# Silu evaluated on ScalarE, and another order for the tail of the first two batches

## What was changed

ScalarE computes Silu of the gate in one instruction and releases the gate's bank itself; VectorE's product of the sigmoid and the gate is gone. In the first duo, VectorE splits three weight pieces between the levels and three behind the two sums `add_y`, where it had split seven between and behind the levels; the second duo now has twelve pieces and not eleven. ScalarE writes the six high pieces at other slots. Both own terms come first and both sums follow; TensorE forms both sums of values back to back, in two banks, ahead of the transposed keys; the state update of both batches moves behind the transposition of the tokens, into the second duo. GpSimd forms its products of r, k and u between the levels 2 to 5 and not at the end of the levels.

```diff
--- before.py
+++ after.py
@@ -187,7 +187,6 @@
         x_lo_done = sem("x_lo_done")
         gate_full = sem("gate_full")
         val_full = sem("val_full")
-        sig_done = sem("sig_done")
         gate_used = sem("gate_used")
         val_used = sem("val_used")
         h_hi_done = sem("h_hi_done")
@@ -291,8 +290,9 @@
                                wo[1][:, c:c + OPC, :].rearrange("p a n -> p (a n)"),
                                o_w1[c * P:(c + OPC) * P, :].rearrange("(a p) n -> p a n", p=P), None))
                 needed["out", c] = len(pieces)
-        EARLY_SLOTS = [3, 5, 7, 9, 11, 13, 14]
-        EARLY = len(EARLY_SLOTS)
+        HI_SLOTS = [3, 4, 5, 10, 11, 11]
+        LO_SLOTS = [3, 5, 7]
+        EARLY = len(HI_SLOTS)
 
 
         x1s2 = x1s[:, :, :].rearrange("p a n -> p (a n)")
@@ -341,17 +341,22 @@
         def nothing(i):
             pass
 
-        def run_tile_0(duo_steps, first_duo_slot, begin, part, end):
+        def run_tile_0(duo_steps, first_duo_slot, begin, late, part, end):
 
             def second_duo_slot(i):
-                if i == 0:
-                    begin(0)
                 part(0, 2 * i)
                 part(0, 2 * i + 1)
+                if i == 0:
+                    late(0)
 
             duo_steps(0, 0, first_duo_slot)
+            begin(0)
             duo_steps(0, 1, second_duo_slot)
             end(0)
+
+        def first_duo(a, duo):
+
+            return first_tile(a) and duo == 0
 
         def run_tile(a, duo_steps, part, end):
 
...
@@ -513,7 +522,8 @@
             def attended(a, duo, j):
 
                 b = 2 * duo + j
-                after(pe, y_taken, a, B, b)
+                y = ps_acc[:, 2, :] if first_duo(a, duo) and j else ps_desk
+                after(pe, y_taken, a, B, 0 if first_duo(a, duo) else b)
                 if isinstance(a, int) and a == 0:
                     after(pe, x_lo_done, duo, KC, 0)
                 elif b == 0:
@@ -531,7 +541,7 @@
                 for q in range(PAIRS):
                     for o in range(2):
                         hd = 2 * q + o
-                        last = mm(ps_desk[:, hd * D:(hd + 1) * D], A[:, j, q, o, :], vL[j][:, hd, :],
+                        last = mm(y[:, hd * D:(hd + 1) * D], A[:, j, q, o, :], vL[j][:, hd, :],
                                   start=(first_tile(a) and hd == 0), stop=(hd == H - 1))
                 last.then_inc(y_full, 1)
 
@@ -615,6 +625,12 @@
                     for j in range(2):
                         scores(a, duo, level, j)
                         slot(2 * level + j)
+                if first_duo(a, duo):
+                    attended(a, duo, 0)
+                    attended(a, duo, 1)
+                    k_token_major(a, duo, 0)
+                    k_token_major(a, duo, 1)
+                    return
                 k_token_major(a, duo, 0)
                 k_token_major(a, duo, 1)
                 attended(a, duo, 0)
@@ -630,7 +646,14 @@
                 x_transposed(n + 1)
                 hidden_out(n, FC - 1)
 
-            run_tile_0(duo_steps, nothing, x_transposed, part, end)
+            def begin(n):
+                x_transposed(n)
+                state_update(0, 0, 0)
+
+            def late(n):
+                state_update(0, 0, 1)
+
+            run_tile_0(duo_steps, nothing, begin, late, part, end)
             run_tile(1, duo_steps, part, end)
             with pe.Fori(2, TILES - 1) as a:
                 run_tile(a, duo_steps, part, end)
@@ -690,14 +713,17 @@
                 src = pieces[n][2]
                 act.dma_start(staged(stage[i], src), src).then_inc(st_in[i], 16)
 
-            def weight_piece(n):
+            def weight_hi(n):
 
                 hi, _, _, gc = pieces[n]
                 i, (before, _) = stage1_of[n], loads_before(n, stage1_of)
                 act.wait_ge(st_in[i], 16 * (before + 1))
                 scale = 1.0 if gc is None else gcol[:, gc:gc + 1]
                 nc.scalar.activation(hi, stage[i], ACT.Copy, scale=scale).then_inc(wt_hi, 1)
-                for later in range(len(stage), len(pieces)):
+
+            def weight_piece(n):
+                weight_hi(n)
+                for later in range(EARLY + len(stage), len(pieces)):
                     if n == max(later - 2, loads_before(later, stage1_of)[1] + 1):
                         load_piece(later)
 
@@ -707,7 +733,7 @@
                 if what == 0:
                     after(act, gate_full, n, FC, f + 1)
                     after(act, h_lo_done, n, FC, f - 1)
-                    nc.scalar.activation(act_h[:, f % 2, toks], ps_gate[:, toks], ACT.Sigmoid).then_inc(sig_done, 1)
+                    nc.scalar.activation(act_h[:, f % 2, toks], ps_gate[:, toks], ACT.Silu).then_inc(gate_used, 1)
                 elif what == 2:
                     after(act, val_used, n, FC, f + 1)
                     after(act, out_done, n, FC, f - 1)
@@ -778,6 +804,13 @@
                             take_top_scores(a, duo, j)
                             copy_r_left(a, duo, j)
                         slot(2 * level + j)
+                if first_duo(a, duo):
+                    squares(a, duo, 0)
+                    squares(a, duo, 1)
+                    normalise(a, duo, 0)
+                    normalise(a, duo, 1)
+                    k_back(a, duo, 0)
+                    return
                 k_back(a, duo, 0)
                 k_back(a, duo, 1)
                 slot(TAIL_AT)
@@ -831,17 +864,26 @@
                     act.wait_ge(mask_ready, 1)
                 load_piece(n)
             act.wait_ge(const_in, 32)
-            nc.scalar.activation(warm[:, :], gcol[:, 0:1], ACT.Sigmoid)
+            nc.scalar.activation(warm[:, :], gcol[:, 0:1], ACT.Silu)
             def weights_early(i):
-                if i in EARLY_SLOTS:
-                    weight_piece(EARLY_SLOTS.index(i))
+                for n, at in enumerate(HI_SLOTS):
+                    if at == i:
+                        weight_hi(n)
+                if i - 1 in LO_SLOTS:
+                    load_piece(len(stage) + LO_SLOTS.index(i - 1))
 
             def part_and_weights(n, p):
                 part(n, p)
                 if p % 2 and p // 2 < len(pieces) - EARLY:
                     weight_piece(EARLY + p // 2)
 
-            run_tile_0(duo_steps, weights_early, x_split_hi, part_and_weights, end)
+            def begin(n):
+                x_split_hi(n)
+                k_back(0, 0, 1)
+                for later in range(EARLY, EARLY + len(stage)):
+                    load_piece(later)
+
+            run_tile_0(duo_steps, weights_early, begin, nothing, part_and_weights, end)
             run_tile(1, duo_steps, part, end)
             with act.Fori(2, TILES - 1) as a:
                 run_tile(a, duo_steps, part, end)
@@ -909,8 +951,6 @@
                 toks = tokens(n)[0]
                 hidden = act_h[:, f % 2, toks]
                 if what == 1:
-                    after(dve, sig_done, n, FC, f + 1)
-                    tt(hidden, hidden, ps_gate[:, toks], ALU.mult).then_inc(gate_used, 1)
                     after(dve, gate_used, n, FC, f + 1)
                     after(dve, val_full, n, FC, f + 1)
                     tt(hidden, hidden, ps_val[:, toks], ALU.mult).then_inc(val_used, 1)
@@ -1013,7 +1053,8 @@
                 b = 2 * duo + j
                 after(dve, own_added, a, B, b + 1)
                 after(dve, y_full, a, B, b + 1)
-                tt(xn[:, b, :], xn[:, b, :], ps_desk[:, 0:DM], ALU.add).then_inc(y_taken, 1)
+                y = ps_acc[:, 2, 0:DM] if first_duo(a, duo) and j else ps_desk[:, 0:DM]
+                tt(xn[:, b, :], xn[:, b, :], y, ALU.add).then_inc(y_taken, 1)
 
             HALVES = [(slice(o * PAD, (o + 1) * PAD), slice(o * D, (o + 1) * D)) for o in range(2)]
 
@@ -1069,6 +1110,14 @@
                     double_blocks(a, duo, level, 1)
                     if level in NEIGHBOURS_AT:
                         neighbour_term(a, duo, NEIGHBOURS_AT.index(level))
+                if first_duo(a, duo):
+                    own_term(a, duo, 0)
+                    own_term(a, duo, 1)
+                    add_y(a, duo, 0)
+                    add_y(a, duo, 1)
+                    for n in range(len(LO_SLOTS), EARLY):
+                        weight_piece(n)
+                    return
                 own_term(a, duo, 0)
                 slot(TAIL_AT)
                 add_y(a, duo, 0)
@@ -1101,15 +1150,22 @@
                                   masks_f[:, T // 2:(1 + MASKED) * T // 2]).then_inc(mask_ready, 1)
             dve.wait_ge(mask_ready, 1)
             def weights_early(i):
-                if i in EARLY_SLOTS:
-                    weight_piece(EARLY_SLOTS.index(i))
+                if i in LO_SLOTS:
+                    weight_piece(LO_SLOTS.index(i))
 
             def part_and_weights(n, p):
                 part(n, p)
                 if p % 2 and p // 2 < len(pieces) - EARLY:
                     weight_piece(EARLY + p // 2)
 
```

(31 more changed lines are left out.)

## The program it belongs to

```python
def _attn_ref(r, k, v, w, u):
    for t in range(S):
        cur = np.einsum('bhd,bhe->bhde', u[None] * kt, vt)
        y[:, :, t] = np.einsum('bhd,bhde->bhe', rt, state + cur)
        state = wt[:, :, :, None] * state + np.einsum('bhd,bhe->bhde', kt, vt)
    return y

def _moe_ref(x, w_gate, w_val, w_out, rms_g):          # 3072 tokens, 384 -> 1536 -> 384
    xn = x / np.sqrt(np.mean(x * x, axis=-1, keepdims=True) + 1e-06) * rms_g
    g = xn @ w_gate
    silu = g * (1.0 / (1.0 + np.exp(-g)))
    return silu * (xn @ w_val) @ w_out

def _moe2_ref(x, w1, w2, w3, w_out):                   # 384 -> 768 -> 384
    h = np.maximum(np.maximum(x @ w1, x @ w2), x @ w3)
    return h @ w_out
```

## The kernel as it stood

| what | value |
|---|---|
| time, median of 3 runs | 1025.79 us (1025.1 to 1026.0) |
| profiled execution, its own time | 1024.53 us |
| span of its profile | 1022.8 us |
| mean granted TensorE clock | 0.988 of full speed |
| TensorE matmul, busy | 985.8 us, 96% |
| VectorE, busy | 608.5 us, 59% |
| GpSimd, busy | 395.4 us, 39% |
| ScalarE, busy | 273.5 us, 27% |
| TensorE share of the chain that ended last | 89% |
| VectorE share of the chain that ended last | 6% |

### One profiled run, no edit

The page is one execution under the profiler, slowest core; times in us unless marked ns, Lnnn a source line. Parts: engine busy times, 40 slices in busy tenths (PEclk is TensorE's granted clock), DMA queues, the critical chain, the costliest instruction groups (busy, mean ns, idle before and its releaser), DMA issues.

```text
span 1022.8 us, 16311 instructions
## 1 busy us (share of the span) xinstructions
PE 985.8 (96%) x5680; PEld 869.4 (85%) x5680; DVE 608.5 (59%) x999; ACT 273.5 (27%) x536; POOL 395.4 (39%) x396
## 2 busy tenths in 40 slices
PE   4788999999999999999999999999999999999998
PEld 3678999888888888888888888888888888898988
DVE  8878699877787877687777768244331212121221
ACT  2333322413133222313132222333321212121211
POOL 5624475554554645355544555122121212111111
PEclk9699999999999999999999999999999999999999
DMA  6633221404030211213030400212201010101000
GB/s 204 181 84 107 79 79 47 125 1 144 12 103 22 99 54 60 63 46 107 0 112 12 133 22 5 93 47 77 93 1 62 10 53 15 46 23 38 23 8 31
DMA packets 36207, 64.52 MB, mean 63 GB/s; under 512 B 4928, under 2 KB 22720, under 8 KB 36160
## 3 DMA queue, kind: packets, MB, share of 16 engines
q1 hardware_dynamic: 30288, 52.12, 16.0%
q10 hardware_dynamic: 5872, 11.80, 3.9%
HBM read 54.46 MB, written 9.44 MB: 62 GB/s over the span
## 4 chain that ended last, share of the span: by engine, by line
PE 89%; DVE 6%; issue 2%; POOL 1%; ACT 1%; DMA 0%; SPq 0%; DVEq 0%; POOLq 0%; ACTq 0%
PE ps_sc L509 10%; PE ps_acc L490 8%; PE ps_acc L492 8%; PE ps_acc L491 8%; PE ps_gate L490 6%; PE ps_val L490 6%; PE ps_val L492 6%; PE ps_val L491 6%; PE ps_gate L492 6%; PE ps_gate L491 6%; PE ps_desk L534 4%; PE ps_sc L492 2%; PE ps_sc L490 2%; PE ps_sc L491 2%; PE ps_desk L529 2%
## 5 line engine op out<-in xcount | busy, mean ns | idle before, releaser
L1181 POOL TENSOR_TENSOR kT<-kT,wT 128x256 f32<-128x256 f32 x164 | 166.3, 1014 | 161.6 <-PE ps_sc L509 117.0
L509 PE MATMUL ps_sc<-rB,kT 128*96 128x128 f32 (+4 forms) x1152 | 156.2, 281 | 18.1 <-DVE rB L944 9.7
L509 PEld LDWEIGHTS ps_sc<-rB,kT 128*96 128x96 f32 (+4 forms) x1152 | 146.8, 182 | 30.2 <-DVE rB L944 17.3
L1154 POOL TENSOR_TENSOR h_lo<-act_h,h_hi 128x512 fp32r<-128x512 f32 (+1 forms) x83 | 102.1, 1230 | 115.2 <-ACT h_hi L714 112.3
L1249 POOL TENSOR_TENSOR h_lo<-h2f,h_hi 128x512 fp32r<-128x512 f32 x36 | 46.2, 1284 | 247.5 <-ACT h_hi L882 247.5
L944 DVE TENSOR_TENSOR rB<-rB,wT 128x512 f32<-128x512 f32 x144 | 118.0, 825 | 37.6 <-PE ps_sc L509 33.7
L490 PE MATMUL ps_gate<-x_hi,wg_hi 128*128 128x512 f32 (+1 forms) x252 | 96.9, 385 | 9.4 <-DVE act_h L913 7.4
L714 ACT ACTIVATE h_hi<-act_h 128x512 fp32r<-128x512 f32 (+1 forms) x84 | 48.0, 571 | 194.7 <-DVE act_h L916 194.5
L968 DVE COPY_PREDICATED A<-mask,ps_sc 126x512 f32<-126x512 uint8 (+4 forms) x120 | 99.9, 832 | 0.0
L490 PE MATMUL ps_acc<-h_hi,wo_hi 128*128 128x512 f32 (+1 forms) x252 | 95.8, 380 | 0.5 <-POOL h_lo L1154 0.3
L490 PE MATMUL ps_val<-x_hi,wv_hi 128*128 128x512 f32 (+1 forms) x252 | 95.8, 380 | 0.0
(11 more groups left out here) (135 smaller groups left out, 1967.3 us busy)
## 6 DMA issues: line engine op xcount, KB each, us to landing
kT<-in_k_channels SPq DMA_DIRECT2D x24, 256.0 KB, 3.6
wT<-in_w_channels SPq DMA_DIRECT2D x24, 256.0 KB, 4.0
rB<-in_r_channels SPq DMA_DIRECT2D x48, 128.0 KB, 2.7
kL<-in_k_tokens SPq DMA_DIRECT2D x24, 192.0 KB, 2.4
rL<-in_r_tokens SPq DMA_DIRECT2D x24, 192.0 KB, 2.5
vL<-in_v_tokens SPq DMA_DIRECT2D x24, 192.0 KB, 2.4
x_scratch<-x1s SPq DMA_DIRECT2D x6, 768.0 KB, 4.5
xn<-x_scratch SPq DMA_DIRECT2D x6, 768.0 KB, 4.3
```

The costliest lines, as they stand in the source:

```text
L509: last = mm(ps_sc[lefts, j, q * T:(q + 1) * T], kT[2 * duo + j][:, q, lefts], rights, start=True, stop=True)
L1154: tt(h_lo[:, f % 2, toks], act_h[:, f % 2, toks], h_hi[:, f % 2, toks].bitcast(F32), ALU.subtract).then_inc(h_lo_done, 1)
L1181: tt(half(kT[b][:, :, :], h, 0), half(kT[b][:, :, :], h, 0), block_decay(b, h, 1), ALU.mult).then_inc(k_scaled, 1)
```

## Measured

Run time stayed within half a per cent, down by 0.29%.

The changed kernel takes 1021.86 us in the median of 20 executions, the kernel before 1025.22 us in 20 beside them: ratio 0.9971, 95% interval 0.9963 to 0.9978. One slow execution of each (5606.6 and 1111.1 us) is left out of the ratio. It is faster by 3.4 us by the medians, about a third of what was forecast, and outside the forecast range. Both of its terms can be found in the traces, and so can what ate them. The profiled execution took 1023.49 us with a span of 1021.8 us.

The account below looks back on a forecast made before the run. TensorE was taken to set the pace from 200 us on, so only the start could gain: 5 us (first duo's tail) + 4 (second duo) + 1 (later tiles) = 10 us, predicting 1015.8 us, between 1010.5 and 1020.5.

Parts of the forecast that it names:

- Both of its terms: Start of the kernel: tail of the first duo, about 5 us, and TensorE's waits in the second duo, 4 us.
- Step 1: From 200 us on TensorE sets the pace, busy 199.15 of 200 us; gains lie only at the start and are kept.
- The 1 us allowed for later tiles: Tiles after the start: VectorE's lost work may give 1 us there.
- Step 2: Tail of the first duo: last sum near 42 us, three pieces fit behind it, gate begins about 5 us earlier.
- Step 3: Second duo: Silu removes VectorE's 5.0 us product, for which TensorE waits 7.4 us; 4 us taken as gain.
- One more piece and the state updates come in, 2 to 3 us: Second duo: work added to VectorE from the first duo, 2 to 3 us, set against Silu's gain.
- The forecast's rival: Start: GpSimd's products cost 6 us, pieces 3, waits change releaser, Silu switches tables; near 1028 us; slower by over 0.2%: chance 0.04.

## Review

### Why the prediction found the direction and missed the size

**The main cause.** The time fell by 3.4 us by the medians and not by 10, since TensorE lost about 5 us in the second duo to weight pieces that came one slot too late. The change splits six weight pieces in the first duo and not seven, so every piece of the second duo moves one slot back. The fifteenth is needed by the gate's seventh block. TensorE reached that block at 79 us, 6 us sooner than before, and stood 4.66 us until VectorE had finished the piece at 83.58 us. With two pieces in the first slot of the second duo, and every engine's work otherwise the same, that wait is gone, and the kernel is 8.5 us faster than the kernel before (1016.5 us against 1024.9) and not 3.4 us.

**Step 1, that only the start can gain: right.** Between 200 and 400 us TensorE is busy for 199.15 us before and after, while VectorE loses 15 us of work. From the second transposition to the end of the span the kernel took 903.8 us before, 903.4 us changed and 903.6 us with the pieces in time. The 1 us allowed for later tiles was at most 0.4. (The room at the start was put at about 33 us of idle TensorE in the first 130; it is 30, as 99.75 us are busy.)

**Step 2, 5 us from the tail of the first duo: right as a start, 4.2 us, but kept only where no piece is late.** The last sum began at 41.9 us, as the forecast had it (42). The gate followed it by 6.2 us, where it had been 5.3: both squares and both roots now stand in one row behind the two sums, and the transposition started 3.5 us behind the last sum and not 2.8. That the three pieces would fit behind the sums was right. The tail with VectorE's product of sigmoid and gate put back gave a ratio of 0.9994 (0.9982 to 1.0007): its 4 to 5 us earlier gate was all lost again at a wait of 4.2 us for the same piece and in the blocks behind it. With Silu and the pieces in time, the tail is worth 4.9 us (1021.4 with Silu alone, 1016.5 with both). Part of the 4.2 us may be clock: before, TensorE was at half clock from 39.0 us on and the second sum of values took 3.65 us:

```profile
43.36 3.65 PE L534 MATMUL ps_desk<-vL,A 128*128 128x48 f32 x16 [1.33 <-DVE xn L1016]
```

With Silu alone, which has the old tail, it was at full clock there almost to the end, the same sum took 2.00 us, and the gate began 0.7 us sooner than before.

**Step 3, 4 of the 7.4 us from Silu in the second duo: near.** Silu alone took the kernel from 1024.9 to 1021.4 us, ratio 0.9964 (0.9952 to 0.9976), 3.5 us. In the trace the stretch from the first gate to the transposition of the next tokens shrank from 66.6 to 63.8 us, 2.8 us. The 7.4 us of waits weren't the measure, for TensorE then waited for VectorE at other lines: between 56 and 130 us the waits for the masked scores grew from 0.9 to 2.7 us and those of the value layer from none to 2.1, while the 7.4 us went. That fits a VectorE that paces this stage and has lost 5.0 us of work (twelve products of 0.42 us), with a part of it lost again in its queue.

**The step that failed** is what the tail hands on to the second duo: "One more piece and the state updates come in, 2 to 3 us". The piece was priced by its length, about 1 us of VectorE, and no wait for a piece was put into the sum. Where the pieces were in time, the added work cost little: from the first gate to the transposition took 63.8 us with Silu alone and 64.2 us with the whole change and the pieces one slot sooner. With the change as it stands it took 70.2 us, and 68.0 in a second execution. The price of the piece was its place: left out of the first duo, it pushed a piece that TensorE needs behind the point at which TensorE, now 6 us earlier, wanted it. Before, the piece was ready 2.2 us ahead of its block (84.18 and 86.43 us); a lead of 6 us for TensorE and only 0.6 us for the piece turns that margin into the wait. The margin could be read in the trace of the kernel before: which piece the block of the second half waits for, and when it ends.

**What the loss is made of.** Between blocks 6 and 7 the lead over the kernel before fell from 6.4 to 2.8 us, at the wait. Half clock followed from about 82 to 89 us, in which the seventh block's matmuls started 0.21 us apart and not 0.12; the lead fell by another 2 us by block 8. By block 9 the lead was 3.3 us again, since there the kernel before has 2.0 us of waits for VectorE of its own. The rest went between blocks 10 and 12, where the lead fell from 3.3 to 0.5 us: the last piece, in the slot ahead of the second batch's neighbour term, kept VectorE for 1.3 us, after 2.4 us in which it had waited for ScalarE's high half of it, and by the timeline the delay went on through GpSimd's products to the sums. TensorE waited 1.1 us for the sum ahead of its last product of values, and then had half clock again for 3.4 us. Both are absent with the pieces one slot sooner: blocks 10 to 12 took 12.5 us there and before, and 15.3 us in the changed kernel. For the first place the share of the clock can be read: with TensorE kept busy through the wait by 40 matmuls whose product is thrown away, the clock stayed at full rate, and the 26 matmuls behind the wait took 3.05 us and not 5.50 (4.55 in a second execution of the changed kernel), so half clock cost 1.5 to 2.5 us there beside the wait of 4.7. How much of that is kept to the end isn't settled: the time was 1020.1 us, against 1021.5 for the changed kernel beside it, with overlapping intervals (0.9939 to 0.9964 and 0.9956 to 0.9981). For the second place the shares are open; the wait and the half clock stood there with the 40 matmuls too.

**The other side, and what it named.** The forecast's rival had Silu make ScalarE change its table around the squares. It didn't: ScalarE has 536 instructions before and after, one table load of 1.28 us before and one after, and Silu takes 535 ns in the mean where the sigmoid took 536. The Trainium skill, "ScalarE activation tables: per-element evaluation and per-set limits", section "What a function is on this engine", says that with the same operands the instruction costs the same whichever table it reads; this trace agrees. The rival also had GpSimd's four products fall on the chain of keys and scores and cost 6 us. At most about 1.2 us of that is seen: the seventh level's scores start at 34.55 us and not at 33.37. Its term that VectorE's pieces delay the second duo by 3 us came nearest to what happened: the delay was about 5 us, by the place of the pieces and not by their number. Its waits that merely change their releaser came true in part: with Silu alone 8.6 us of waits became 5.3.

### What to carry to other kernels

When an item is taken out of a queue that is worked in program order, look up what each later item feeds: one slot later costs nothing for most and several microseconds for the one whose reader stands right behind it. A margin of a producer ahead of its reader is spent by everything that makes the reader earlier, so a gain upstream is to be checked against the next thing that the reader waits for, with its time from the old trace. Two parts of a change should be timed alone before they are added up: here Silu alone was worth 3.5 us, and the new tail nothing as it stood and 4.9 us once the pieces came one slot sooner.

### What the hardware showed that was not expected

**Waits of a few microseconds and less were followed by half clock, but not each of them.** In the changed kernel TensorE had been at the full 2.4 GHz from 52 us on, with no wait over 0.4 us. With the wait of 4.66 us it was at 1.2 GHz for 6.8 us in one execution (from 1.4 us before the end of the wait), and behind the same wait of 4.67 us for 3.4 us in another; with the sigmoid and its product put back, a wait of 4.23 us was followed by 3.4 us. A wait of 0.9 to 1.1 us, behind which TensorE was busy again, was followed within 2.5 us by half clock of 3.4, 3.4 and 6.8 us in three executions. The Trainium skill, "TensorE: Matmul & The Clock Gate", part 1, puts it as "the default state is throttled, and activity releases the throttle"; the records agree in so far as each of these falls came during or behind idle time. Other waits brought none: the kernel before stayed at 2.4 GHz from 57 to 130 us through waits of 1.81, 1.36 and 1.28 us, and the kernel with the pieces in time through one of 1.73 us. So a length of wait that brings half clock can't be read from these traces, and that the wait of about 1 us was the cause of the second half clock isn't shown. How long the half clock lasts differs between executions of one kernel, and it moves the time: from the first gate on, two executions of the changed kernel with spans of 1021.8 and 1019.5 us differ by two half clocks, each about 3.4 us longer in the slower one, and by nothing else over 0.2 us. The changed kernel's times spread from 1019.6 to 1025.8 us, and for the rest of them no trace tells whether it is this.

**GpSimd's work between VectorE's costs VectorE too.** The timeline of the changed kernel:

```profile
32.04 1.19 POOL L1224 TENSOR_TENSOR prod<-prod,ub 128x384 f32<-128x384 f32 x1
32.30 1.48 DVE L984 TENSOR_TENSOR rB<-rB,wT 128x512 f32<-128x512 f32 x1
...
34.31 0.67 DVE L984 TENSOR_TENSOR rB<-rB,wT 128x512 f32<-128x512 f32 x1
```

The same product of VectorE takes 0.67 us alone and 1.48 us when it starts 0.26 us behind a product of GpSimd; it then ends 0.55 us behind GpSimd's end, as if it had waited for it. It took 1.47 to 1.48 us in each of the five profiled executions with GpSimd's products at their new places, and 0.68 or 0.69 us in the two with the old places. The Trainium skill, "SBUF — State Buffer", section "SBUF: two separate sides", says that the port pair that the two share is a lock held for a whole instruction, taken by the first; these two rows agree with it. It works the other way round as well: the product of `rL` and `kL` that GpSimd starts at 28.67 us, 0.06 us behind one of VectorE's (28.61 us, 0.68 long), takes 1.48 us, and 1.00 us in three executions in which it starts clear of one. The price of 1.49 us that the forecast's rival put on each of GpSimd's products was read from a row of this kind. The 0.8 us by which VectorE's product was longer may be the larger part of the 1.2 us by which the seventh level's scores came later. The kernel with GpSimd's products put back behind the levels was not tried, so that is not shown, and the starts of these scores vary: 33.37 and 33.55 us in the two executions with the old places, 33.85 to 34.64 in the five with the new.
